# The six score matmuls of a pair of heads issued in turns between the heads

### What does this kernel compute?

```python
def _attn_ref(q, k, v, n_global, n_local):
    scores = scale * np.matmul(q, k.transpose(0, 1, 3, 2))
    ...
    scores = np.where(keep, scores + bias, -1000000000.0)
    a = np.exp(scores - np.max(scores, axis=-1, keepdims=True))
    a = a / (np.sum(a, axis=-1, keepdims=True) + 1e-09)
    return np.matmul(a, v)

x = heads side by side, [1536, 512]
h = x @ w_in;  x = np.maximum(0.01 * h, h) @ w_out      # first MLP
h = x @ w_in;  return (P(h) / (Q(h) + 1e-6)) @ w_out    # second MLP, P and Q polynomials
```

### What does the change do?

The loop over the three products becomes the outer one and the loop over the two heads the inner one, so the order is first head, second head, first head, and so on. The wait for `x_lo_done`, which stood between the heads, now stands ahead of all six. Each head still signals `s_ready` behind its third matmul.

```diff
                 hp, c = j % KD, half0(j)
-                for h in range(2):
-                    r = slice(h * D, (h + 1) * D)
-                    if h == 1 and before(j) is not None:
-                        pe.wait_ge(x_lo_done, 2 * before(j) + 2)
-                    dst = ps[:, bank_set(j) + h, c * P:W]
-                    for i, (q_part, k_part) in enumerate(((0, 0), (0, 1), (1, 0))):
+                if before(j) is not None:
+                    pe.wait_ge(x_lo_done, 2 * before(j) + 2)
+                for i, (q_part, k_part) in enumerate(((0, 0), (0, 1), (1, 0))):
+                    for h in range(2):
+                        r = slice(h * D, (h + 1) * D)
+                        dst = ps[:, bank_set(j) + h, c * P:W]
                         keys = kq[r, hp, k_part, c:2].rearrange("p a b -> p (a b)")
                         mm = pe.matmul(dst, kq[r, hp, q_part, 2], keys, start=i == 0, stop=i == 2)
-                    mm.then_inc(s_ready, 1)
+                        if i == 2:
+                            mm.then_inc(s_ready, 1)
```

### What does the profiler show before the change?

How to read it: one execution, slowest core, us unless ns; L and a number is a source line. 1 busy time by engine, 2 the same in 40 slices (tenths; PEclk the granted TensorE clock), 3 DMA queues, 4 the chain that set the end, 5 groups by cost and what they waited for, 6 DMA issues and landing times.

```text
span 666.6 us, 9696 instructions
## 1 busy us (share of the span) xinstructions
PE 636.8 (96%) x3128; PEld 518.4 (78%) x3128; DVE 439.9 (66%) x1012; ACT 366.4 (55%) x793; POOL 481.1 (72%) x646
## 2 busy tenths in 40 slices
PE   3777999999999999999999999999999999999996
PEld 2666778888788888887888888888888888888885
DVE  4888555555565555554322229988888888888885
ACT  2677444444465455443322227766676666776664
POOL 3898986778777777776776677777766677777652
PEclk9999999999999999999999999999999999999999
DMA  6536841120202020000333330000010000000001
GB/s 142 128 95 153 258 142 34 32 64 0 64 1 64 0 64 1 1 1 5 115 103 93 99 96 0 1 0 1 1 63 2 0 1 1 33 31 1 0 2 63
DMA packets 71865, 32.68 MB, mean 49 GB/s; under 512 B 49792, under 2 KB 66176, under 8 KB 71808
## 3 DMA queue, kind: packets, MB, share of 16 engines
q1 hardware_dynamic: 71808, 32.00, 17.2%
HBM read 28.84 MB, written 3.15 MB: 48 GB/s over the span
## 4 chain that ended last, share of the span: by engine, by line
PE 87%; POOL 7%; DVE 2%; issue 2%; ACT 1%; DMA 1%; DVEq 0%; SPq 0%; POOLq 0%
PE ps L546 39%; PE ps L515 39%; PE ps L460 3%; POOL arena L374 2%; PE ps L470 2%; POOL v_lo L339 2%; PE ps L481 1%; PE ps L482 1%; PE ps L483 1%; POOL v_hi L337 1%; POOL kq L382 1%; POOL arena L388 1%; DMA counts<-in_n_local_dram 1%; PE ps L446 0%; PE ps L447 0%
## 5 line engine op out<-in xcount | busy, mean ns | idle before, releaser
L515 PE MATMUL ps<-xT_hi,wi_hi 128*128 128x512 f32 x384 | 152.8, 398 | 1.2 <-issue 0.9
L515 PE MATMUL ps<-xT_hi,wi_lo 128*128 128x512 f32 x384 | 150.2, 391 | 0.0
L515 PE MATMUL ps<-xT_lo,wi_hi 128*128 128x512 f32 x384 | 149.7, 390 | 0.0
L355 POOL TENSOR_TENSOR wi_lo<-w_raw,wi_hi 128x512 fp32r<-128x512 f32 x96 | 124.4, 1296 | 8.0
L365 POOL TENSOR_TENSOR wo_lo<-w_raw,wo_hi 128x512 fp32r<-128x512 f32 x96 | 124.2, 1294 | 8.0
L350 POOL TENSOR_SCALAR wi_hi<-w_raw 128x512 fp32r<-128x512 f32 x96 | 59.3, 618 | 51.4 <-PE ps L515 51.4
L363 POOL TENSOR_SCALAR wo_hi<-w_raw 128x512 fp32r<-128x512 f32 x96 | 59.8, 623 | 46.4 <-PE ps L546 46.4
L928 DVE TENSOR_TENSOR g_lo<-ps,g_hi 128x512 fp32r<-128x512 f32 x96 | 65.9, 687 | 32.9 <-ACT g_hi L730 32.6
L730 ACT ACTIVATE g_hi<-ps 128x512 fp32r<-128x512 f32 x96 | 57.8, 602 | 51.9 <-DVE ps L922 44.1
L515 PEld LDWEIGHTS ps<-xT_hi,wi_hi 128*128 128x128 f32 x384 | 72.2, 188 | 14.8 <-issue 1.6
L515 PEld LDWEIGHTS ps<-xT_lo,wi_hi 128*128 128x128 f32 x384 | 72.2, 188 | 14.3
(11 more groups left out here) (77 smaller groups left out, 1213.2 us busy)
## 6 DMA issues: line engine op xcount, KB each, us to landing
w_raw<-in_moe_w_in_dram SPq DMA_DIRECT2D x32, 256.0 KB, 3.1
w_raw<-in_moe_w_out_dram SPq DMA_DIRECT2D x32, 256.0 KB, 3.7
arena<-in_q_dram SPq DMA_DIRECT2D x12, 256.0 KB, 2.9
arena<-in_k_dram SPq DMA_DIRECT2D x12, 256.0 KB, 3.6
arena<-in_v_dram SPq DMA_DIRECT2D x12, 256.0 KB, 3.7
out_dram<-arena SPq DMA_DIRECT2D x12, 256.0 KB, 2.1
arena<-in_v_dram SPq DMA_DIRECT2D x10, 192.0 KB, 3.1
arena<-in_v_dram SPq DMA_DIRECT2D x10, 64.0 KB, 1.9
```

The costliest lines, as they stand in the source:

```text
L355: pool.tensor_tensor(wi_lo[:, n % 2], w_raw[:, n % NF, 0:512], wi_hi[:, n % 2].bitcast(F32), ALU.subtract).then_inc(wi_lo_done, 1)
L515: mm = pe.matmul(dst, ws[:, n % 2, w], xs[:, kd, tok], start=i == 0, stop=i == 3 * KD - 1)
```

### How long did it take before?

| | before |
|---|---|
| median of 3 runs | 668.25 us |
| span of the profiled execution | 666.6 us |
| TensorE matmul busy | 636.8 us (96%) |
| weight loads busy | 518.4 us (78%) |
| VectorE busy | 439.9 us (66%) |
| ScalarE busy | 366.4 us (55%) |
| GpSimd busy | 481.1 us (72%) |
| score matmuls (L460), all | 288, of them 180 from 75.7 to 301.0 us |

### What happened to the run time?

The kernel needs nearly the same time, 0.49% more.

| | before | after |
|---|---|---|
| median | 668.22 us (666.46 to 668.27, 5 runs) | 671.04 us (670.24 to 671.64, 5 runs) |
| ratio to before | | 1.0049, 95% interval 1.0036 to 1.0062 |
| span of the profiled execution | 666.6 us | 669.8 us |
| TensorE matmul busy | 636.8 us (96%) | 636.3 us (95%) |
| weight loads busy | 518.4 us | 516.5 us |

The account below looks back on a forecast made before the run. TensorE was taken to bound the kernel from 69 us. 30 pairs times (0.12 to 0.25 minus 0.1) gives 0.6 to 4.5 us gained; taking 1.6 us gives 666.6 us, range 663.4 to 669.4.

Parts of the forecast that it names:

- The chain runs along TensorE from 69 us, so what is lost there arrives: From 69 us the chain of waits follows TensorE almost without a gap; score matmuls hold 3% of it, about 20 us.
- The six take 0.67 us, which neighbouring heads could shorten by 0.12 to 0.25: Six score matmuls of a pair: overlapping heads would gain 0.12 to 0.25 us, the lower gain if weight loads set the pace.
- One overlap is already present where the heads meet; turns would bring three: Six score matmuls: last starts 0.47 us after the first; three overlaps would make it 0.22, weight loads near 0.35.
- The moved wait makes TensorE start the scores 0.1 us later: Ahead of a pair's scores: waiting for the previous pair's low part costs some 0.1 us, 3 us over 29 pairs at most.
- The sum: Over 30 pairs of heads: 0.12 to 0.25 minus 0.1 us each, 0.6 to 4.5 us gained; 1.6 us taken.
- The strongest way to slower: Scores: no added overlap, wait plus exposed weight load cost 0.15 us times 29; 672.5 us at worst, near 670 if a third returns.

### Why was the prediction wrong?

The main cause of the measured outcome is the moved wait: all six score matmuls of a pair now stand behind VectorE's subtraction for the previous pair, where before only the second head's three did. With the wait alone moved ahead of the six and their order left as it was, the kernel took 671.18 us, 1.0049 of before, and the full change took 671.04 us, also 1.0049. Issuing the heads in turns adds nothing that the runs could tell from zero: from the last matmul ahead of the scores to the first behind them, 29 pairs sum to 31.96 us with the wait alone moved and to 31.98 us with the full change, against 29.23 us before.

- **The chain runs along TensorE from 69 us, so what is lost there arrives.** Right. Of the 2.75 us lost around the scores the stage shows 2.32, and with the wait alone moved, where 2.73 us are lost around them, it shows 2.78.
- **"The six take 0.67 us, which neighbouring heads could shorten by 0.12 to 0.25".** The size came true at its lower end, 0.12, but the step failed: it is not the turns that give it. The 0.67 us already held an unmet wait. In the old order the six took 0.56 us, both with the wait alone moved ahead of them and with the previous pair's weighted values one matmul earlier, so that the wait was over in time; in turns they took 0.55. The prediction read the 0.11 to 0.12 us that the wait cost as the pace of the matmuls and credited the turns with it. The trace of before could have told: its very first pair in the stage, for which the wait was long over, shows the shorter time in the old order,

```profile
75.67 0.62 PE L460 MATMUL ps<-kq 64*128 64x256 f32 x6
76.22 0.50 PE L546 MATMUL ps<-g_hi,wo_hi 128*128 128x512 f32 x1
```

  that is 0.55 us. No table of waits named it, since TensorE counts as busy while the first head's matmuls are still passing through; the sign was that this pair and one more that was free of the wait (its subtraction ended at 182.62, its scores began at 182.99) took 0.55 us, and the others with 256 columns 0.67 to 0.71, one of them 1.02.
- **"One overlap is already present where the heads meet; turns would bring three".** Not shown: the turns bring no overlap that the old order with its wait met lacks. Read in steps of 0.01 us, the six start at 167.75, 167.76, 167.95, 167.98, 168.07 and 168.10 after the change, in twos. In the old order with the wait met they start at 299.14, 299.15, 299.36, 299.37, 299.48 and 299.49, also in twos. In both the last starts 0.35 us after the first. With the unmet wait between the heads they start at 166.98, 167.11, 167.21, 167.33, 167.34 and 167.46: the first three one by one, and the last 0.48 us after the first. So there is an overlap, and an unmet wait between the heads takes from it. The records don't say which head a start belongs to, so how the old order comes to its twos stays open. The Trainium skill, page "TensorE: Matmul & The Clock Gate", section "The mechanism" of its part on packing small matmuls, has it that matmuls on different row groups of the array, as the two heads' are, run concurrently, starting some 4 ns apart. This case's twos agree with it only in kind: in turns the two starts of a pair lie 0.01, 0.03 and 0.03 us apart, wider than the page's figure, and in blocks of three 0.01 us.
- **"The moved wait makes TensorE start the scores 0.1 us later".** Right in kind, too small, and this is the term of the sum that turned its sign: the gap ahead of the scores grew from 0.33 to 0.57 us, so 0.24. The prediction compared the subtraction's end, 167.06, with the start of the scores, 166.99, as if TensorE could start at once. After the change the subtraction ends at 167.61 and the first score matmul starts at 167.76, 0.15 us later; the weight load itself starts only at 167.72.
- **The sum.** The previous pair's output reaches its end a fixed time behind the weighted values: from the start of their last matmul to the end of the subtraction pass 1.23 us, before (165.83 to 167.06) as after (166.38 to 167.61). From there to the first matmul behind the scores pass 0.60 us when the first head's work is already under way (167.06 to 167.66), 0.70 us when all six stand behind the wait (167.61 to 168.31), and 0.71 us with the wait alone moved (303.76 to 304.47). That tenth of a microsecond, in the 28 of the 29 pairs whose wait was unmet, makes 2.8 us by this estimate; 2.75 were measured. The prediction's 0.12 to 0.25 minus 0.1 was in truth 0.12 minus 0.24.
- **"The strongest way to slower".** It named what happened to the wait and that the turns bring no overlap, with 0.15 us a pair; measured were 0.10. By its own numbers 29 times 0.15 won back by a third ends at 668.25 + 2.9 = 671.15 us and not near 670, which is close to the 671.04 measured. The chance of a loss over 0.2% was put at 0.14, and the range ended at 669.4, below both figures.
- **The rest of the 3.2 us between the profiled executions** is a granted clock that fell to 0.50 during the last twelve matmuls (4.59 us against 2.98). In ten of 25 runs of the kernel before the mean clock is as low, so the drop also comes without the change. Why it comes in some runs only is open.

### What carries over to other kernels?

A reordering that lets two streams alternate also moves every wait that only one of them needed to the front of both; before counting what the turns save, count what the other stream did while the wait ran. Time a group of instructions first at a place where its waits are long met, and take the difference to the usual time as the wait, though no table of waits names it. When a result may have two causes, run half of the edit alone: here the moved wait by itself cost as much as the whole.

### What did the runs show of the hardware that was not expected?

Score matmuls on the two halves of the contraction rows (64 rows each, 256 columns) took 0.55 us for six in turns and 0.55 to 0.56 us in blocks of three; with 128 columns the six took 0.48 us in turns and 0.48 to 0.49 us in blocks. In all of these the wait ahead of them was met or moved ahead of all six. Halving the columns thus saves only 0.07 us of 0.55.

The clock can fall for the last few microseconds of a kernel after an idle stretch of 1.9 us, in some executions and not in others. Behind that same stretch the profiled execution with the full change shows it and the one of the kernel before doesn't; the kernel before with only the weighted values one matmul earlier shows it again, and there the clock is back at its full level in the last of these windows:

```profile
659.00:660.00 1.00, 1.00 (x4) 0.76 (x4) 0.00 (x0) 0.31 (x1) 0.00 (x0) 0.55 0.00 0
660.00:661.00 1.00, 1.00 (x4) 0.81 (x3) 0.00 (x0) 0.32 (x2) 0.00 (x0) 0.50 0.00 0
661.00:662.00 1.00, 1.00 (x3) 0.72 (x3) 0.00 (x0) 0.57 (x1) 0.00 (x0) 0.50 0.68 262
662.00:663.00 1.00, 1.00 (x4) 0.56 (x2) 0.00 (x0) 0.60 (x1) 0.00 (x0) 0.74 0.58 227
663.00:664.00 1.00, 0.11 (x1) 0.00 (x0) 0.00 (x0) 0.60 (x1) 0.00 (x0) 1.00 0.38 145
```
